# New slots for the second element's spectra and the weight sums, a third product buffer, and another order of the last pair's passes

**Trace summary.** The page is one execution under the profiler, slowest core; times in us unless marked ns, Lnnn a source line. Parts: engine busy times, 40 slices in busy tenths (PEclk is TensorE's granted clock), DMA queues, the critical chain, the costliest instruction groups (busy, mean ns, idle before and its releaser), DMA issues.

```text
span 1112.8 us, 17230 instructions
## 1 busy us (share of the span) xinstructions
PE 1104.5 (99%) x6911; PEld 985.2 (89%) x6911; DVE 961.5 (86%) x1099; ACT 663.0 (60%) x785; POOL 650.6 (58%) x479
## 2 busy tenths in 40 slices
PE   9999999999999999999999999999999999999998
PEld 7568999898999989989889999999999999999997
DVE  5758999999988898899988898888888888888887
ACT  5866666666656555655555556555555555555653
POOL 1836687787856556666647455555555555455453
PEclk9999999999999999999999999999999999999999
DMA  9972315234020331321219510110110110110100
GB/s 262 262 217 73 91 48 137 56 110 137 20 81 17 124 114 45 114 95 64 95 64 344 180 38 1 38 38 1 38 38 1 38 38 1 38 37 1 38 19 19
DMA packets 57752, 88.28 MB, mean 79 GB/s; under 512 B 4808, under 2 KB 45384, under 8 KB 57672
## 3 DMA queue, kind: packets, MB, share of 16 engines
q1 hardware_dynamic: 57472, 87.03, 25.3%
q10 hardware_dynamic: 200, 0.15, 0.0%
HBM read 53.87 MB, written 33.29 MB: 78 GB/s over the span
## 4 chain that ended last, share of the span: by engine, by line
PE 92%; DVE 4%; POOL 1%; DMA 1%; ACT 1%; issue 1%; SPq 0%; DVEq 0%; ACTq 0%; POOLq 0%
PE bank L1140 15%; PE bank L1145 15%; PE bank L1141 15%; PE bank L1179 13%; PE bank L1168 13%; PE bank L1166 13%; PE bank L1117 2%; DVE g_lo L915 1%; PE bank L987 1%; PE bank L1042 1%; PE bank L1040 1%; DVE g_raw L930 1%; PE bank L1019 1%; PE bank L1000 0%; PE bank L1050 0%
## 5 line engine op out<-in xcount | busy, mean ns | idle before, releaser
L614 POOL TENSOR_TENSOR g_raw<-g_raw 128x250 f32<-128x250 f32 (+1 forms) x191 | 281.0, 1471 | 391.1 <-DVE g_raw L940 391.1
L915 DVE TENSOR_TENSOR g_lo<-g_raw,g_hi 128x1750 fp32r<-128x1750 f32 (+1 forms) x191 | 424.2, 2221 | 45.1 <-ACT g_hi L626 44.5
L750 ACT ACTIVATE g_raw<-bank 128x500 f32<-128x500 f32 (+1 forms) x384 | 226.4, 591 | 320.4 <-PE bank L1145 281.1
L626 ACT ACTIVATE g_hi<-g_raw 128x1750 fp32r<-128x1750 f32 (+1 forms) x191 | 318.9, 1670 | 50.7 <-POOL g_raw L617 49.3
L1168 PE MATMUL bank<-g_hi,w_lo 128*128 128x250 f32 (+1 forms) x1337 | 320.1, 279 | 0.0
L1166 PE MATMUL bank<-g_hi,w_hi 128*128 128x250 f32 (+1 forms) x1337 | 319.5, 279 | 0.0
L1140 PE MATMUL bank<-in_hi,w_hi 128*128 128x500 f32 (+1 forms) x768 | 302.2, 394 | 2.0 <-DVE g_raw L930 2.0
L1141 PE MATMUL bank<-in_hi,w_lo 128*128 128x500 f32 (+1 forms) x768 | 298.3, 388 | 0.0
L1168 PEld LDWEIGHTS bank<-g_hi,w_lo 128*128 128x128 f32 x1337 | 252.7, 189 | 7.5
L1166 PEld LDWEIGHTS bank<-g_hi,w_hi 128*128 128x128 f32 x1337 | 252.5, 189 | 7.4
L617 POOL TENSOR_TENSOR g_raw<-g_raw 128x250 f32<-128x250 f32 (+1 forms) x191 | 247.8, 1298 | 15.0
(11 more groups left out here) (89 smaller groups left out, 607.3 us busy)
## 6 DMA issues: line engine op xcount, KB each, us to landing
filt_b<-filt SPq DMA_DIRECT2D x36, 256.0 KB, 4.7
v_rows<-v_out_b SPq DMA_DIRECT2D x24, 256.0 KB, 4.0
vc<-v_rows SPq DMA_DIRECT2D x22, 256.0 KB
w_rows<-s_hi SPq DMA_DIRECT2D x8, 704.0 KB, 4.6
w_rows<-s_lo SPq DMA_DIRECT2D x8, 704.0 KB, 3.2
w_hi<-w_rows SPq DMA_DIRECT2D x8, 704.0 KB, 5.0
w_lo<-w_rows SPq DMA_DIRECT2D x8, 704.0 KB, 7.0
w_raw<-w SPq DMA_DIRECT2D x8, 512.0 KB, 6.7
```

Source lines behind the costliest of these rows:

```text
L614: pool.tensor_tensor(g_raw[:, r, T2, 0:h], g_raw[:, r, B22, 0:h], g_raw[:, r, T1N, 0:h], ALU.add).then_inc(t2_ready, 1)
L626: return act.activation(dst, src, ACT.Copy)
L750: act.activation(g_raw[:, r, 2 * j:2 * j + 2, 0:h], h_ps[j][:, 0:2 * h].rearrange("p (j d) -> p j d", j=2), ACT.Relu, scale=-1.0 if n < SL ...
L915: dve.tensor_tensor(g_lo[:, q, B11:T4 + 1, 0:h], g_raw[:, q, B11:T4 + 1, 0:h], g_hi[:, q, :, 0:h], ALU.subtract).then_inc(g_lo_ready, 1)
```

**Timings so far.**

| what | value |
|---|---|
| median of 3 runs | 1115.37 us (1115.21 to 1116.49) |
| profiled execution, its own time | 1114.61 us |
| its span in the trace | 1112.8 us |
| PE busy | 1104.5 us, 99% of the span |
| PEld busy | 985.2 us, 89% |
| DVE busy | 961.5 us, 86% |
| ACT busy | 663.0 us, 60% |
| POOL busy | 650.6 us, 58% |
| granted TensorE clock | 1.00 over the span |
| PE's share of the chain that ended last | 92% |

**Reference program.**

```python
def reference(x, filt_r, filt_i, moe_w_in, moe_w_out, moe_alpha, moe2_w_in, moe2_w_out):
    X = np.fft.rfft(x, axis=1)                       # x: (2, 3008, 256)
    y = np.fft.irfft(X * (filt_r + 1j * filt_i)[None], n=3008, axis=1)
    x = y.reshape(6016, 256)
    h = x @ moe_w_in                                 # 256 -> 2048
    g = np.maximum(h, 0.0) + moe_alpha * np.minimum(h, 0.0)
    x = g @ moe_w_out                                # 2048 -> 256
    h = np.maximum(x @ moe2_w_in, 0.0)
    return h * h @ moe2_w_out
```

**Patch.** The constants blob loses its unused forward matrix, and the stage-one matrix `a` of the second element moves to a tile of its own (`const_a1_sb`), loaded later by a DMA of its own. `const_full` now lives only in the first stage's memory. `f1`, the second element's transform, gets three places for its products (`deep=3`) where it had two. `B_SLOT` and `W2_SLOT` get other values. In the last group the product pair (3, 0) goes to a bank of its own (`y_ps[0]`), the order of the last two pairs' passes is another, and `combine` of the last group adds C12 and C21 in two operations.

```diff
 C_COLS = 2 * P
-F_A1, F_X = 0, ROWS
-F_V, F_W, F_I = F_X + P, F_X + 2 * P, F_X + 3 * P
+F_V, F_W, F_I = 0, P, 2 * P
 FULL_COLS = F_I + P
...
 A_SLOT = [None] * AHEAD_A + [0, 1, 2, 2, 3, 3, 4, 4]
-B_SLOT = [12, 14, 16, 20, 22, 24, 28, 30, 32, 34, 36, 38]
+B_SLOT = [11, 12, 14, 15, 19, 20, 22, 23, 27, 28, 30, 31]
 V_LAG = 4
...
 LATE_W = 5
-W2_SLOT = [45, 51, 57, 63, 69, 75, 81, 88]
+W2_SLOT = [38, 45, 51, 58, 66, 74, 82, 88]
 W2_LOW = ((3, 0, 4), (4, 4, 8), (5, 8, W_T))
...
-        const_full = sb(ctx, "const_full", [P, FULL_COLS])
+        const_a1_sb = sb(ctx, "const_a1", [ROWS, ROWS])
         const_y_sb = sb(ctx, "const_y_sb", [P, 2 * Y_WIDE])
...
         const_raw = sb(before, "const_raw", [P, C_COLS])
+        const_full = sb(before, "const_full", [P, FULL_COLS])
         const_a_sb = sb(before, "const_a_sb", [P, BLOCK_AT[BLOCKS]])
...
         f1_scope = ExitStack()
-        f1 = Spectral(f1_scope, ctx, nc, "b1", 1, deep=2, raw=2, filters=2, v_raw=2, x_raw=4, a_raw=4, group=1,
+        f1 = Spectral(f1_scope, ctx, nc, "b1", 1, deep=3, raw=2, filters=2, v_raw=2, x_raw=4, a_raw=4, group=1,
                       a_ps=bank[6:8], x_ps=bank[6:7], v_ps=bank[7:8])
...
-        const_a_loaded, const_loaded = sem("const_a_loaded"), sem("const_loaded")
+        const_a_loaded, const_a1_loaded, const_loaded = sem("const_a_loaded"), sem("const_a1_loaded"), sem("const_loaded")
         const_ready = sem("const_ready")
...
         g_hi_ready, g_lo_ready = sem("g_hi_ready"), sem("g_lo_ready")
-        m_done, down_done = sem("m_done"), sem("down_done")
+        m_done, m3_done, down_done = sem("m_done"), sem("m3_done"), sem("down_done")
         m1_ready, c_ready = sem("m1_ready"), sem("c_ready")
...
             sp.dma_start(const_raw[:, :], consts).then_inc(const_loaded, 16)
-            sp.dma_start(const_full[:, :], consts_full[:, :]).then_inc(const_loaded, 16)
+            sp.dma_start(const_full[:, :], consts_full[:, 0:FULL_COLS]).then_inc(const_loaded, 16)
             sp.dma_start(sign_sb[:, :], sign).then_inc(const_loaded, 16)
...
             load_w1(0)
+            sp.dma_start(const_a1_sb[:, :], consts_full[0:ROWS, FULL_COLS:FULL_COLS + ROWS]).then_inc(const_a1_loaded, 16)
             for n in range(2, f0.filters):
...
                                 f1.y_lo_ready)
-                    for q in range(FP):
-                        for at, a, b in W2_LOW:
-                            if W2_SLOT[q] + at == n:
-                                pool.wait_ge(s_hi_ready, q + 1)
-                                low(s_lo[:, a:b, :], s_raw[:, a:b, :], s_hi[:, a:b, :], s_lo_ready)
+                for q in range(FP):
+                    for at, a, b in W2_LOW:
+                        if W2_SLOT[q] + at == n:
+                            pool.wait_ge(s_hi_ready, q + 1)
+                            low(s_lo[:, a:b, :], s_raw[:, a:b, :], s_hi[:, a:b, :], s_lo_ready)
...
             copy(ct[:, M1, 0:h], m_ps[0][:, 0:h]).then_inc(m1_ready, 1)
-            act.wait_ge(c_ready, 4 * LAST_G + 4)
+            act.wait_ge(c_ready, 4 * LAST_G + 5)
             act.dma_start(out[P:2 * P, FIRST[LAST_K] + LAST_H:FIRST[LAST_K] + 2 * LAST_H], ct[:, C21, 0:LAST_H]
...
                 dve.tensor_tensor(ct[:, C22, 0:h], m_ps[2][:, 0:h], ct[:, U3, 0:h], ALU.add).then_inc(c_ready, 1)
+                if g == LAST_G:
+
+                    dve.wait_ge(m3_done, 1)
+                    dve.tensor_tensor(ct[:, C12, 0:h], y_ps[0][:, 0:h], ct[:, U4, 0:h], ALU.add).then_inc(c_ready, 1)
+                    dve.wait_ge(down_done, (g + 1) * FP)
+                    dve.tensor_tensor(ct[:, C21, 0:h], m_ps[3][:, 256:256 + h], ct[:, U3, 0:h],
+                                      ALU.add).then_inc(c_ready, 1)
+                    return
                 dve.wait_ge(down_done, (g + 1) * FP)
...
                     pe.wait_ge(f0.t_lo_ready, done(B_UNITS - 4 + AHEAD_BANK[u]))
+                pe.wait_ge(const_a1_loaded, 16)
                 pe.wait_ge(x_ahead_loaded[u // 2], 16)
-                pe.matmul(m_ps[AHEAD_BANK[u % 4]][0:ROWS, :], const_full[0:ROWS, F_A1:F_A1 + ROWS], x_ahead[:, u, :],
+                pe.matmul(m_ps[AHEAD_BANK[u % 4]][0:ROWS, :], const_a1_sb[:, :], x_ahead[:, u, :],
                           start=True, stop=True).then_inc(f1.a_done, 1)
...
                 pe.wait_ge(f1.x_loaded[u % f1.xs], (u - AHEAD_A) // f1.xs * 16 + 16)
-                pe.matmul(f1.a_ps[ps][0:ROWS, :], const_full[0:ROWS, F_A1:F_A1 + ROWS], f1.x_raw[:, u % f1.xs, :],
+                pe.matmul(f1.a_ps[ps][0:ROWS, :], const_a1_sb[:, :], f1.x_raw[:, u % f1.xs, :],
                           start=True, stop=True).then_inc(f1.a_done, 1)
...
+            def sum_at(g, b, side):
+
+                if g == LAST_G and (b, side) == (3, 0):
+                    return y_ps[0][:, 0:LAST_H]
+                return m_ps[b][:, side * 256:side * 256 + HALF[g % GROUPS]]
+
             def late_low(n):
...
-            def down_high(n):
+            def down_high(n, products=PRODUCTS):
                 g, p = divmod(n, FP)
...
                 pe.wait_ge(g_hi_ready, n + 1)
-                for b, side, tile, piece in PRODUCTS:
-                    o = m_ps[b][:, side * 256:side * 256 + h]
+                for b, side, tile, piece in products:
+                    o = sum_at(g, b, side)
                     if first and g > 0 and side == 0:
...
                     pe.matmul(o, w_hi[:, p, tile, :], g_hi[:, q, piece - B11, 0:h],
-                              start=(first and side == 0), stop=False, skip_group_check=True)
+                              start=(first and (side == 0 or g == LAST_G and b == 3)), stop=False, skip_group_check=True)
                     pe.matmul(o, w_lo[:, p, tile, :], g_hi[:, q, piece - B11, 0:h], start=False, stop=False,
...
                 for b, side, tile, piece in products:
-                    o = m_ps[b][:, side * 256:side * 256 + h]
-                    mm = pe.matmul(o, w_hi[:, p, tile, :], g_lo[:, q, piece, 0:h], start=False, stop=last,
-                                   skip_group_check=True)
-                    if last and (b, side) in ((0, 0), (1, 1), (2, 1)) or final and b == 0:
+                    o = sum_at(g, b, side)
+                    mm = pe.matmul(o, w_hi[:, p, tile, :], g_lo[:, q, piece, 0:h], start=False,
+                                   stop=(last or final and b < 3), skip_group_check=True)
+                    if (last or final) and (b, side) in ((0, 0), (1, 1), (2, 1)):
                         mm.then_inc(m_done, 1)
...
                         pe.wait_ge(t4_last, 1)
-                    o = m_ps[b][:, side * 256:side * 256 + LAST_H]
-                    mm = pe.matmul(o, s_raw[:, tile, :], g_raw[:, q, piece, 0:LAST_H], start=False, stop=True,
+                    o = sum_at(LAST_G, b, side)
+                    mm = pe.matmul(o, s_raw[:, tile, :], g_raw[:, q, piece, 0:LAST_H], start=False, stop=(b == 3),
                                    skip_group_check=True)
-                    if (b, side) in ((1, 1), (2, 1)):
-                        mm.then_inc(m_done, 1)
-                if products[-1] == PRODUCTS[-1]:
-                    mm.then_inc(down_done, 1)
-
-            down_high(LAST_N - 1)
+                    if b == 3:
+                        mm.then_inc((m3_done, down_done)[side], 1)
+
             pe.wait_ge(s_sums_ready, FP)
+
+
+            down_high(LAST_N - 1, PRODUCTS[:5])
             pe.wait_ge(g_ready, 2 * LAST_N + 2)
-
-            down_last(PRODUCTS[:2])
+            down_last(PRODUCTS[:4])
             down_low(LAST_N - 1, PRODUCTS[:3])
-            down_last(PRODUCTS[2:3])
+            down_last(PRODUCTS[4:5])
             down_low(LAST_N - 1, PRODUCTS[3:5])
-            down_last(PRODUCTS[3:5])
-            down_low(LAST_N - 1, PRODUCTS[5:])
-            down_last(PRODUCTS[5:])
+            for product in (PRODUCTS[5:6], PRODUCTS[6:]):
+                down_high(LAST_N - 1, product)
+                down_low(LAST_N - 1, product)
+                down_last(product)
...
     blob_1 = np.concatenate(_split(fwd) + _split(inv), axis=1).astype(np.float32)
-    full = np.zeros((P, FULL_COLS), np.float32)
+    full = np.zeros((P, FULL_COLS + ROWS), np.float32)
     one_side = a[0, :, :, 0, :].transpose(0, 2, 1).reshape(HROWS, HROWS)
...
     blocks = np.concatenate([sides[b * P:(b + 1) * P, HROWS * i:HROWS * e] for b, (i, e) in enumerate(BLOCK_SIDES)], axis=1)
-    full[:ROWS, F_A1:F_A1 + ROWS] = a.reshape(ROWS, ROWS)
+    full[:ROWS, FULL_COLS:] = a.reshape(ROWS, ROWS)
     full[:, F_I:F_I + P] = np.eye(P)
-    full[:, F_X:F_X + P] = fwd
     full[:, F_V:F_V + P] = inv
...
```

**After the run.** Change in run time: -0.13%.

The changed kernel took 1114.2 us (median of 22 runs, 1113.4 to 1116.55), the kernel before 1115.74 us in the same comparisons (22 runs, 1114.3 to 1117.24). The ratio is 0.9987 with a 95% interval of 0.9981 to 0.9993, so between 0.8 and 2.1 us were gained. The profiled execution took 1115.03 us, with a span of 1112.1 us.

A forecast was written before the change was run, and what follows sets the result against it. The prediction took TensorE, busy for 99% of the span, to bound the kernel. It summed 1115.4 - 0.5 (slots) - 0.25 (end) - 0.1 (constants load) = 1114.6 us, with a range of 1112.6 to 1117.2 us.

The forecast's parts named there:

- about 2.0 us of old waits going: TensorE's waits in the slots: the dense old stretch's 1.2 us wait and the weight sums' smaller ones were expected to fall.
- TensorE's work is unchanged and only idle time can move: Whole span: TensorE busy for 99%, same matmuls after the change, so only its idle time and the span's ends can move.
- At most 2.2 us of idle time is to be had in the slots: Slots: 2.0 us in three waits for the activation on VectorE and 0.2 us for a low part; gain at most 2.2 us.
- The neighbouring spectra bring about 1.5 us of new waits, and the slots net -0.5 us: Slots: old waits fall, about 1.5 us of new ones appear; slack ahead of `up` shrinks to 0 to 1 us but mostly holds.
- A spectrum unit costs VectorE 0.69 + 4 x 0.38 = 2.2 us: Spectrum units: VectorE needs 2.2 us for each, GpSimd 1.49 us in y_lo alone.
- Neighbouring spectra are what costs: Slots such as 11 and 12, 14 and 15: in a neighbouring pair VectorE's multiply begins late and later work follows.
- GpSimd's backlog delays the low parts and VectorE behind it: Neighbouring slots: GpSimd's T2 and T4 come late behind VectorE's late multiply, and the high and low parts follow.
- The third product buffer keeps the inverse from blocking a product: Second element's products: the third buffer keeps the inverse from blocking a product; no separate size given.
- The end gives 0.25 us: Kernel's end: VectorE's first combine starts some 0.2 us sooner, last operation half as wide; ends 0.2 to 0.3 us sooner.
- The smaller constants load gives 0.1 us in front: Front of the kernel: 0.1 us allowed for the smaller constants load, where the profile rows show no wait.
- The way to the slower side: Three groups: GpSimd's backlog delays VectorE over 1 us in each, TensorE stalls about 4 us, 1117 us; slower by over 0.2%: 0.13.

**Why the prediction was right in its total, and where its parts were off.**

The 192 slots of the kernel stand in groups of eight, p = 0 to 7. The excess of a slot is its length less that of an undisturbed slot with the same work.

The change made the kernel 1.54 us faster by the medians (1115.74 to 1114.2 us, ratio 0.9987, interval 0.9981 to 0.9993), and its main cause is the new places of the second layer's weight sums. In the old places two of the eight sums ran on VectorE in slots with p = 2, where it makes two low parts of g (the activation's output less its rounded high part), and each held TensorE up by 0.6 us in the next slot. With these sums alone moved in the kernel before, one line, it took 1114.47 us against 1115.82 and the stage of slots 48 to 95 fell from 261.96 to 260.63 us; with four sums put on such slots in the changed kernel, it took 1117.24 us and the stage 262.89 us. The whole change brought that stage to 260.12 us.

The forecast was 1114.6 us, in a range of 1112.6 to 1117.2, with a change within 0.2% the likeliest. The measured ratio lies there. That the total fits is in part luck: the forecast had about 2.0 us of old waits going and 1.5 us of new ones coming, and the stages show 3.3 us going (1.44 at slots 35 and 36 and 1.84 among the weight sums) and 2.5 us coming, so that two errors nearly cancelled. Term by term:

- **TensorE's work is unchanged and only idle time can move.** Right: busy 1104.5 and 1104.4 us, and the 95 slots of the second layer took 490.53 us in both.
- **At most 2.2 us of idle time is to be had in the slots.** Wrong. The view of the waits lists 2.2 us in the kernel before, but its slots were 3.4 us longer than undisturbed ones with the same work (1.31 and 0.13 us at slots 35 and 36, and 0.61, 0.37, 0.60 and 0.40 us at four others). With no fourth spectrum in a group and no sums at p = 2 the slots took 2.81 us less than before (234.93 + 260.64 against 236.42 + 261.96 us), more than my bound. The waits view names the cause; the length of a slot gives the size.
- **The neighbouring spectra bring about 1.5 us of new waits, and the slots net -0.5 us.** The net was -0.78 us, made of two larger parts: +1.06 us among the spectra and -1.84 us among the weight sums. The new excesses in slots 8 to 47 sum to 2.4 us (0.47, 0.58, 0.13, 0.60, 0.23, 0.13 and 0.22), against 1.4 us before; the last of them, at slot 43, belongs to the first weight sum, which moved to 38, and is gone in the kernels that have it at 45. The fall among the weight sums was mis-sized: I left it inside the net, and it alone was more than three times that net. The gain came from where the sums stand, not from their wider spacing: with the spacing still 6 the move off p = 2 gave 1.33 of the 1.84 us. The other 0.5 us is 0.39 us at slot 67 and 0.14 at slot 75, which that move left standing and the change did not; no run separates them from the spacing.
- **A spectrum unit costs VectorE 0.69 + 4 x 0.38 = 2.2 us.** The four y_im operations overlap, so that their mean of 0.38 us counts too much: they kept VectorE busy for 15.5 / 12 = 1.3 us a unit, 2.0 us with y_re. In slots 14 and 15 of the changed kernel they took 1.6 us. Nothing in the sum hung on it.
- **Neighbouring spectra are what costs.** Only in part. With the pairs 11 and 12, 19 and 20, 27 and 28 kept but the fourth unit of each group of eight slots (15, 23, 31) gone, no slot of that stretch was over by more than 0.12 us. VectorE gets to the fourth unit's multiply when TensorE is already in the next slot, p = 0, just ahead of the group's combine at p = 1 and the two low parts at p = 2. So VectorE has no idle time left from 154.46 us until it ends, at 175.54 us, the low part for which TensorE waits in slot 19. The 0.47 us at slot 15 is a cost of neighbours: there TensorE waits for VectorE's y_im of slot 14 (0.2 us in the waits), since all spectra share one PSUM bank and the kernel lets the next one in only when that multiply is done.
- **GpSimd's backlog delays the low parts and VectorE behind it.** Right in kind, and it stalled where I took the slack to hold: 0.47 us at slot 15 and 0.58 us at slot 19. Two kernels that leave a part of the work out show it. With 0.83 us less of GpSimd's addition (1.29 to 0.46 us) for every fourth unit, the excesses at 19, 27 and 31 fell from 0.58, 0.60 and 0.23 us to under 0.12; with 0.93 us less of VectorE's multiply (1.61 to 0.68 us) those at 19 and 27 fell to 0.20 and 0.15. The excess at 15 stayed in both (0.48 and 0.47 us), so for it GpSimd's part is not shown. The link is that the two take turns: VectorE's low part of g took 3.07 us when GpSimd's y_lo (the spectrum product's low part) was running at its start, and 1.97 us when y_lo was already over. The Trainium skill, page "SBUF — State Buffer", section "SBUF: two separate sides", says that a VectorE operation with two SBUF inputs and a GpSimd operation that reads SBUF hold their shared ports as an exclusive lock for the whole instruction. The trace agrees: y_lo ran 1.23 us into the low part, which took 1.10 us longer.
- **The third product buffer keeps the inverse from blocking a product.** Right, and it is what makes the new slots possible: with two places and the new slots the kernel took 1134.46 us. By itself, with the old slots, the new memory layout gave nothing (1115.66 against 1115.71 us).
- **The end gives 0.25 us.** It gave 0.35 us from the last slot to VectorE's last operation (11.73 to 11.38 us), but by another way. The first combine, which I had 0.2 us sooner, began 8.88 us after the start of the last slot and 8.91 us before the change. The half-width last operation, which I counted, earned nothing: with the own bank and the two narrow operations but the old order of the passes the stretch took 11.78 us, since one 0.67 us operation had become two of 0.41 us. The new order earned it all, because VectorE's second combine follows the first at once instead of waiting 0.41 us for a matmul.
- **The smaller constants load gives 0.1 us in front.** Not shown. The first slot began at 63.2 to 64.6 us in four profiles with the old loads and at 63.0 to 65.3 us in ten with the new ones, means of 64.05 and 64.10 us. The profile after shows 0.53 us more there than the one before, which is that scatter.

The way to the slower side that the forecast named (over 1 us of stall in each of three groups, 1117 us) did not come: the three groups together had about 2.1 us of excess at slots 15 to 33, and the old stall at 35 went. The repeatable stages sum to -1.13 us, the terms of the forecast to -0.85 us.

What stays open is the 0.4 us at slots 67 and 91 in the kernel before. GpSimd's lows of the weight sums run there, and the excesses went where the sums in question stood elsewhere (at 66 instead of 63 or 64; at 90 instead of 88, which brought 0.95 us at slot 95), but no run moved them alone. The 0.93 us at slot 35, left when the spectrum in slot 34 was moved to 35, went with the spectrum in slot 32: without it VectorE's low part there met only the last 0.2 us of GpSimd's t_lo and took 2.05 us instead of 3.06. Those two kernels differ in other slots too, so this is read from the timelines and not from a change of that unit alone.

The change did not take all that was to be had: with no fourth spectrum in a group and no sum at p = 2 the kernel took 1112.21 us, ratio 0.9965 to the one before, 2.0 us less in the slots than the changed kernel.

**What to carry to other kernels.**

When side work is fitted into the slots of a bound engine, ask of every helper engine which slot of the period is its fullest, and keep side work off that slot; where helpers are as full as here, the slots just ahead of it matter too. The average load of a helper does not show this. Read stalls from the length of a slot against an undisturbed one with the same work, since the list of waits showed a third too little here. And put side work of VectorE and GpSimd so that they don't meet: 0.8 us taken from GpSimd made one operation of VectorE 1.1 us shorter.

**What the runs showed of the hardware that I had not expected.**

TensorE's granted clock can turn a stall of 2 to 3 us into more. With two product places it was 1.00 while TensorE worked without a break, 0.80 in a window in which TensorE was busy for 1.30 of 3 us, and 0.63 in the 3 us behind it; a 500-column matmul then took 0.62 us in place of 0.39 us. The waits for VectorE, three of 2.0 us and three of 2.6 us, came to 13.8 us and the stage grew by 22.0 us. Stalls of 0.5 to 1.3 us left the granted clock at 1.00 in the kernels before and after.
